# The small products of a recurrence regrouped among the matmuls of a dense network

**Trace summary.** The page is one execution under the profiler, slowest core; times in us unless marked ns, Lnnn a source line. Parts: engine busy times, 40 slices in busy tenths (PEclk is TensorE's granted clock), DMA queues, the critical chain, the costliest instruction groups (busy, mean ns, idle before and its releaser), DMA issues.

```text
span 1035.1 us, 25038 instructions
## 1 busy us (share of the span) xinstructions
PE 1020.3 (99%) x11070; PEld 843.4 (81%) x11070; DVE 586.4 (57%) x1118; ACT 442.9 (43%) x779; POOL 9.9 (1%) x19
## 2 busy tenths in 40 slices
PE   9999999999999999999999999999999999999998
PEld 5598888777777777777888888888888888888886
DVE  6878859778678777943466445244344353343322
ACT  7754644645545544553576433232232232232221
POOL 1000000000000000000000000000000000000000
PEclk9999999999999999999999999999999999999999
DMA  9203025013212402301502230210110110110101
GB/s 331 92 27 161 3 61 175 5 34 108 99 33 67 140 3 56 101 3 33 184 31 63 91 133 1 61 42 12 50 41 31 31 41 1 31 41 1 31 1 31
DMA packets 33371, 64.13 MB, mean 62 GB/s; under 512 B 3632, under 2 KB 21936, under 8 KB 31856
## 3 DMA queue, kind: packets, MB, share of 16 engines
q1 hardware_dynamic: 32816, 61.75, 19.0%
q10 hardware_dynamic: 448, 0.79, 0.3%
HBM read 49.12 MB, written 13.41 MB: 60 GB/s over the span
## 4 chain that ended last, share of the span: by engine, by line
PE 90%; DVE 4%; ACT 2%; DMA 2%; issue 1%; SPq 0%; ACTq 0%; DVEq 0%
PE bank L828 21%; PE hps L1492 19%; PE acc L1510 19%; PE acc L856 10%; PE hps L828 7%; PE hps L856 4%; PE acc L1538 2%; PE bank L1399 1%; PE bank L1418 1%; PE bank L1426 1%; PE bank L1370 1%; PE bank L1444 1%; PE bank L1461 1%; PE bank L1358 1%; DVE outer L1190 1%
## 5 line engine op out<-in xcount | busy, mean ns | idle before, releaser
L730 ACT ACTIVATE g<-bank 128x512 f32<-128x512 f32 x72 | 43.1, 599 | 241.0 <-PE bank L828 120.7
L1492 PE MATMUL hps<-xh,w1h 128*128 128x512 f32 (+1 forms) x336 | 127.7, 380 | 2.2 <-DVE g L1302 2.1
L1510 PE MATMUL acc<-g1h,w2h 128*128 128x512 f32 (+1 forms) x336 | 127.1, 378 | 0.4 <-issue 0.4
L1492 PE MATMUL hps<-xl,w1h 128*128 128x512 f32 (+1 forms) x336 | 122.0, 363 | 0.0
L1510 PE MATMUL acc<-g1l,w2h 128*128 128x512 f32 (+1 forms) x336 | 121.8, 363 | 0.0
L1510 PE MATMUL acc<-g1h,w2l 128*128 128x512 f32 (+1 forms) x336 | 121.8, 362 | 0.0
L1492 PE MATMUL hps<-xh,w1l 128*128 128x512 f32 (+1 forms) x336 | 121.8, 362 | 0.0
L1106 ACT ACTIVATE g1h<-g 128x512 fp32r<-128x512 f32 (+1 forms) x112 | 63.9, 571 | 128.5 <-DVE g L1302 114.7
L1097 ACT ACTIVATE g<-hps,half_c 128x512 f32<-128x512 f32 (+1 forms) x112 | 69.5, 621 | 68.1 <-PE hps L1492 66.8
L1310 DVE TENSOR_TENSOR g1l<-g,g1h 128x512 fp32r<-128x512 f32 (+1 forms) x112 | 68.4, 611 | 48.8 <-ACT g1h L1106 48.5
L1302 DVE SCALAR_TENSOR_TENSOR g<-hps,g 128x512 f32<-128x512 f32 (+1 forms) x112 | 68.2, 609 | 41.1 <-ACT g L1100 40.6
(11 more groups left out here) (239 smaller groups left out, 2033.3 us busy)
## 6 DMA issues: line engine op xcount, KB each, us to landing
kqT<-kq SPq DMA_DIRECT2D x11, 1024.0 KB, 7.3
v_in<-v SPq DMA_DIRECT2D x6, 768.0 KB, 5.4
k_in<-k SPq DMA_DIRECT2D x6, 768.0 KB, 5.5
x2d<-x2s SPq DMA_DIRECT2D x18, 256.0 KB, 5.5
x2t<-x2d SPq DMA_DIRECT2D x6, 768.0 KB, 5.1
y<-y_t SPq DMA_DIRECT2D x44, 96.0 KB, 2.2
x2d<-prob SPq DMA_DIRECT2D x20, 192.0 KB, 2.9
v_in<-x2d SPq DMA_DIRECT2D x10, 384.0 KB, 3.3
```

Source lines behind the costliest of these rows:

```text
L730: act.activation(silu[:, f % 2, :], gps[f % 2][:, :], ACT.Silu).then_inc(e_silu, 1)
L1492: last = pe.matmul(hps[f % 2][:, 0:WIDTH[n]], wt[:, kk, P * f:P * f + P], xx[:, kk, COLS[n]], start=(kk == 0 and e == 0), stop=(kk == KD - ...
L1510: last = pe.matmul(acc[j][:, 0:WIDTH[n]], wt[:, f, P * j:P * j + P], gg[:, f % 2, 0:WIDTH[n]], start=(f == 0 and e == 0), stop=(f == NF1 - ...
```

**Old kernel.**

| | before |
|---|---|
| median of three runs | 1037.28 us |
| the profiled execution, its own time | 1036.92 us |
| its span in the profile | 1035.1 us |
| PE busy | 1020.3 us (99%) |
| DVE busy | 586.4 us (57%) |
| ACT busy | 442.9 us (43%) |
| granted TensorE clock, mean | 0.999 |
| chain that ended last: PE, DVE, ACT, DMA | 90%, 4%, 2%, 2% |

**Task.**

```python
for t in range(S):                       # _attn_ref, k_n is k normed
    kt, vt, bt = (k_n[:, :, t], v[:, :, t], beta[:, :, t, None])
    y[:, :, t] = np.einsum('bhd,bhde->bhe', q[:, :, t], state)
    v_old = np.einsum('bhde,bhd->bhe', state, kt)
    state = state + bt[:, :, :, None] * np.einsum('bhd,bhe->bhde', kt, vt - v_old)
...
h = x @ w_in                             # _moe_ref
g = np.where(h >= 1, h, np.where(h <= -1, 0.0, (h + 1) ** 2 / 4))
x = g @ w_out
...
silu = gate * (1.0 / (1.0 + np.exp(-gate)))   # _moe2_ref, gate = xn @ w_gate, val = xn @ w_val
y = silu * val @ w_out
```

**Change tried.** From step 1 on, `groups` gives the order and the places of the step's products. In steps 1 to 4 a half has the places GQ with Z, X with GK of the next step, KS, U, QS with PU, KU; in the last step it has Z with Z and X with X for the two halves, GQ stays where it was, and the rest is as in the other steps. The prefixes `pe:` and `ev:` split a unit into TensorE's part and the eviction: the evictions of GK and `vn` (a scaling of the values on VectorE) come two weights of the list later than their product; the other evictions stay with their product. QS takes its matmuls in another order and signals when those of `m` = 1 are issued, with four of `m` = 0 behind the signal.

```diff
@@ -81,17 +81,28 @@
     return out + ([] if c else [(("vn", c, n), 9) for n in range(HALVES)])
 
 
-def solve(c):
-
-    out = [(kind, c, hf) for kind in ("up", "Z", "X") for hf in range(HALVES)]
-    if 0 < c < NSTEP - 1:
-        out += [("GK", c + 1, hf) for hf in range(HALVES)]
+def side(u, which):
+
+    if ":" not in u[0]:
+        return u
+    of, kind = u[0].split(":")
+    return (kind,) + u[1:] if of == which else ("none", 0, 0)
+
+
+def groups(c):
+
+    grams = 0 < c < NSTEP - 1
+    out = []
+    if grams:
+        for hf in range(HALVES):
+            out.append((3, [("GQ", c, hf), ("Z", c, hf)], []))
+            out.append((4, [("X", c, hf), ("pe:GK", c + 1, hf)], [("ev:GK", c + 1, hf), ("vn", c, hf)]))
+    else:
+        out.append((3, [("Z", c, 0), ("pe:Z", c, 1)], [("ev:Z", c, 1)]))
+        out.append((3, [("X", c, 0), ("pe:X", c, 1)], [("ev:X", c, 1), ("vn", c, 0), ("vn", c, 1)]))
+    for hf in range(HALVES):
+        out += [(3, g, []) for g in ([("KS", c, hf)], [("U", c, hf)], [("QS", c, hf), ("PU", c, hf)], [("KU", c, hf)])]
     return out
-
-
-def serial(c):
-
-    return [(kind, c, hf) for hf in range(HALVES) for kind in ("KS", "U", "QS", "PU", "KU")]
 
 
 NPIECE = NCHUNK * PIECES
@@ -151,6 +162,7 @@
 LEAD = 530
 DENSE = 480
 LAST = 0.91
+LATER = 2.0
 
 
 def next_body(k, left):
@@ -170,18 +182,18 @@
         if e == ("xd", k, 1):
             turned = at
     lead, last = (turned, LAST - 0.02) if k == 1 else (at, LAST)
-    us = solve(k) + serial(k)
-    if k == 1:
-        ev += [((done + 68 + 10 * hf) / total, ("GQ", k, hf)) for hf in range(HALVES)]
-    else:
+    if k == NSTEP - 1:
         ev += [(0.04 + 0.05 * hf, ("GQ", k, hf)) for hf in range(HALVES)]
-    begin = None
-    for n, u in enumerate(us):
-        ev.append((lead + (last - lead) * n / len(us), u))
-        if us[n - 1][0] == "X":
-            ev.append((lead + (last - lead) * (n + 0.5) / len(us), ("vn", k, us[n - 1][2])))
-        if u == ("GK", k + 1, HALVES - 1):
-            begin = max(at, lead + (last - lead) * (n + 1) / len(us))
+    gs = groups(k)
+    step = (last - lead) / sum(w for w, _, _ in gs)
+    begin, ev = None, ev + [(lead + n * 4 * step / HALVES, ("up", k, n)) for n in range(HALVES)]
+    lead += step
+    for w, units, later in gs:
+        ev += [(lead, u) for u in units]
+        ev += [(lead + LATER * step, u) for u in later]
+        lead += w * step
+        if later and later[0][0] == "ev:GK":
+            begin = max(at, lead)
     rest = []
     if k + 1 < NSTEP:
         at = begin
...
@@ -1419,16 +1434,21 @@
                                                      start=True, stop=True)
                             last.then_inc(p_u, 1)
                         elif kind == "QS":
-                            for h in range(H):
-                                for bp, m in BY_ROW_BP:
-                                    r, i = slice(C * bp, C * bp + D), NPAIR * hf + H * m + h
-                                    if c:
-                                        last = pe.matmul(bank_of(u, m ^ bp)[C * m:C * m + D, C * h:C * h + C], state[r, H * m + h, :],
-                                                         kqT[c % 2][r, 1, i, :], start=(h == 0), stop=False, skip_group_check=True)
-                                    else:
-                                        last = pe.matmul(bank_of(u, m ^ bp)[C * m:C * m + C, D * h:D * h + D], kqT[c % 2][r, 1, i, :],
-                                                         state[r, H * m + h, :], start=(h == 0), stop=False, skip_group_check=True)
-                            last.then_inc(p_qs, 1)
+                            for n in range(H + LAG):
+                                for m in (1, 0):
+                                    h = n if m else n - LAG
+                                    if not 0 <= h < H:
+                                        continue
+                                    for bp in range(BP):
+                                        r, i = slice(C * bp, C * bp + D), NPAIR * hf + H * m + h
+                                        if c:
+                                            last = pe.matmul(bank_of(u, m ^ bp)[C * m:C * m + D, C * h:C * h + C], state[r, H * m + h, :],
+                                                             kqT[c % 2][r, 1, i, :], start=(h == 0), stop=False, skip_group_check=True)
+                                        else:
+                                            last = pe.matmul(bank_of(u, m ^ bp)[C * m:C * m + C, D * h:D * h + D], kqT[c % 2][r, 1, i, :],
+                                                             state[r, H * m + h, :], start=(h == 0), stop=False, skip_group_check=True)
+                                    if m and h == H - 1:
+                                        last.then_inc(p_qs, 1)
                         elif kind == "PU":
 
                             pe.wait_ge(s_gq, quarter(c, hf, NQH - 1))
```

More of the change, by code:

```diff
@@ L232, in banks @@
     out, held, at = {}, [None] * NPSUM, 0
-    for u in [u for plan in PLANS for u in plan]:
+    for u in [side(u, "pe") for plan in PLANS for u in plan]:
         if u[0] in ("piece", "first"):
@@ L1134, in _ @@
                         for u in plan:
+                            u = side(u, "ev")
                             attention(u)
@@ L1338, in banks_free @@
                                         pe.wait_ge(s_xb, evictions(v, j))
+                    LAG = 2
                     BY_ROW_BP = ((0, 0), (1, 1), (0, 1), (1, 0))
@@ L1544, in _ @@
                         for u in plan:
+                            u = side(u, "pe")
                             attention(u)
```

**Outcome.** The edit cost 1.0% of the run time.

The change made the kernel slower: 1047.28 us (median; 1043.57 to 1054.28) against 1037.51 us before in the same comparison, a ratio of 1.0101 with a 95% interval of 1.0073 to 1.0129. I had forecast 1030.8 us.

What follows compares the result with a forecast made beforehand. The prediction took TensorE as the bound, busy 20.00 of 20 us. Joined pairs save 9.5 us, less 2 for waits at second products and 1 for returning waits: 6.5 us, giving 1030.8 us, range 1027 to 1035.

Steps and rivals of the forecast that it cites:

- TensorE bounds the stretch: In the stage that the change touches, TensorE is busy 20.00 of 20 us, VectorE 16.61; only TensorE's time can shrink.
- the stretch that I read: The profile window behind the claimed bound: TensorE busy 20.00 of 20 us, longest kind of wait in the kernel 2.1 us.
- a place on its own costs 0.34 us over its products: Where TensorE goes from wide matmuls to small ones and back: 0.10 + 0.13 + 0.11 = 0.34 us saved per joined pair.
- a joined product starts 0.01 to 0.02 us after the last record of the one before it: Where a small product follows another directly, nearly no time is lost, so a joined pair saves about 0.34 us.
- bank waits take another 0.05 to 0.1 us off: At the second product's head, bank waits and PU's wait for QS take this off each pair, 2 us in all.
- the new order inside QS costs nothing: The reordered matmuls inside QS were priced at nothing.
- the 7.5 that remained of 9.5: Saving from 28 joined pairs, 9.5 us at most, after 2 us off for waits at the second products' heads.
- A few waits come back, about 1 us: GQ's evictions move to where VectorE is busiest and three banks turn over faster, costing about 1 us.
- The slower case that I named: Bunched products and evictions starve over three banks, 16 us lost against 9.5 gained, ending near 1044; slower had chance 0.07.

**Why the prediction was wrong.**

**The main cause.** The change moved the evictions of the gram GK two places behind their product, and this, mostly in step 1, cost more than all that the joined places brought. With the evictions back at their product and nothing else altered, TensorE's order included, the kernel takes 1037.25 us instead of 1047.28 (ratio to the kernel before 0.9990 instead of 1.0101). GK is the gram of the keys for the next step; GQ, Z, X, KS, U, QS, PU and KU are the other small products of the attention. With only the scaling of the values left late it takes 1037.04 us, so it is the eviction, which holds two of the three banks, and not the scaling. In step 1 places are closest in time, as its tiles have 256 columns and their matmuls start 0.12 us apart: with step 1 alone in its old order the ratio is 1.0010, and with nothing late either it is 0.9990. Late evictions so cost 0.2% in steps 2 to 5, and most of the 1.1% in step 1, whose new order costs nothing that can be measured without them (1037.25 against 1037.05 us).

**How it costs.** In two ways of about the same size. The kernel with the evictions back has TensorE's instructions in the very order of the changed one, so the two traces can be laid side by side. Between 55 and 500 us TensorE's gaps are 12.9 us in the changed kernel and 7.1 with the evictions back. Of these 5.8 us, 2.6 are KS and GQ waiting for the gram's copy on ScalarE (1.7 and 0.9), and some 3 are stalls inside GK and Z for which the profile shows no wait. The stretches at 1.2 GHz instead of 2.4, the tail of the kernel left out, are 17.1 us against 6.8, which is worth about 5 us. Together that is nearly all of the 10.9 us between the two spans. In the four executions of the changed kernel the time goes with the clock: 1043.57, 1045.36, 1049.21 and 1054.28 us at mean granted clocks of 0.996, 0.995, 0.991 and 0.988, on average 0.9925; with the evictions back ten executions average 0.9967.

Against the kernel before, the balance of the profiled execution is: gaps of 6.2 us before and 12.9 after, so 6.7 more; about 8 for the clock, which before did not fall until the tail; about 3.5 less through joined places. That is some 11 us, where the span grew by 12.3; the last 1 us is not accounted for.

**The wait that would have stayed.** The new order of step 1 brings two waits of its own, whatever the place of the gram's eviction. X waits 1.6 to 1.8 us in the four traces that have this order. It ends 0.10 us behind Z's eviction on ScalarE, although the profile names GQ's on VectorE, which had ended 0.4 us before X started. Both evictions stand behind the same thing: VectorE copies parts of the inverse (L1255) until 111.5 us, then makes the network's `g`, then evicts GQ's bank, while ScalarE first waits for that `g` (`g1h`) and only then evicts Z. In the same traces the first wide matmuls of step 2's tile wait 1.0 and 0.6 us for their input, which is made from the attention's output. Neither wait is in the traces with step 1 in its old order.

**The prediction's steps, one by one.**

- That TensorE bounds the stretch: right for the stretch that I read, in step 2, and not where the loss fell. In step 1 of the kernel before (80 to 160 us) TensorE was busy for 73.9 of 80 us, which is 6.1 us idle, nearly all of its gaps, with VectorE near 18 of 20 at the start:

```profile
80.00:100.00 20.00, 18.56 (x257) 17.53 (x256) 18.00 (x48) 8.67 (x22) 0.00 (x0) 1.00 0.38 159
120.00:140.00 20.00, 17.18 (x548) 15.24 (x540) 13.10 (x29) 9.23 (x22) 0.00 (x0) 1.00 0.10 23
```

- That a place on its own costs 0.34 us over its products: right. From the starts in the trace, a wide matmul to the first small one takes 0.325 us, the last small one to the next wide 0.140 and that one to the one behind it 0.337, less two ordinary distances of 0.233.
- That a joined product starts 0.01 to 0.02 us after the last record of the one before it, and that bank waits take another 0.05 to 0.1 us off: too little. The head of Z behind GQ is 0.148 us, that of GK behind X 0.121, that of PU behind QS 0.213. Only where both products are of a kind (Z behind Z, X behind X in the last step) is it 0.045.
- That the new order inside QS costs nothing: wrong by itself, it costs 0.15 us (1.04 instead of 0.90 us from first to last start). QS with PU together so save nothing (0.34 - 0.21 - 0.15). Putting the old order back changed little, 1036.42 against 1037.05 us with overlapping intervals, since PU then waits 0.18 us for QS.
- So the saving was about 0.75 us a step and 3.5 us in all, not the 7.5 that remained of 9.5. With no late eviction and step 1 as before, which leaves 22 of the 28 pairs, the measured gain is 0.9 us of 1037.9 (0.1 to 2.0), where this counting gives some 2.4 (three QS that stand alone pay their 0.15 us too); the rest is open.
- "A few waits come back, about 1 us": this is the step that turned the sign. I counted idle time alone and by a guess. It was 6.7 us, and I left out that the clock falls behind such waits, about 8 us more. The late evictions stood in the diff; I noted them as part of the change and never laid them against the bank turn: GQ and Z, then X and GK, go through three banks, and KS needs a bank that GK has just filled.
- The slower case that I named (1044 us, products starving over three banks) had the right place and no price for the clock. I had blamed the bunching. Bunching alone is not it: with the evictions back, and every pair joined, nothing is lost. But it made the late evictions dearer. With the pairs pulled apart and the rest of the change kept the kernel takes 1045.05 us, 2.2 less than the changed one, although its 28 more places cost about 5 us by estimate; in its trace the gaps fell from 12.9 to 9.1 us and the low stretches from 17.1 to 6.8.

The Trainium skill, "Perfetto Trace Analysis", section "Optimization Strategy", says that gaps that recur on the engine that should be saturated can mean too little PSUM for what comes next. The waits of KS and GQ for `gram` in the trace after are such gaps (four, 2.6 us together). Here the number of banks was not what had to change: with the same three banks and the evictions back at their product all four are gone.

**What stays open.** Moving the work on VectorE behind which X waits in step 1 was not tried. By the times above, an earlier eviction of GQ alone would not have let X start sooner, and one of Z alone only 0.3 us sooner. Nor is it shown why TensorE stalled inside GK in step 2 and inside Z in step 3, for 1.1 and 2.1 us. Stalls of 1 us or more inside these two products appear in the two traces that have joined places and late evictions in these steps, and in none of the others, whose longest is 0.4 us. The section on the hardware has what the trace shows of them.

**What to carry to other kernels.**

Where a tight ring of PSUM banks feeds a saturated TensorE, the eviction's place in the order of the evicting engine is as much part of the schedule as the matmul's: follow each bank from product to eviction to next product before moving either. Price a wait on TensorE by what it may do to the clock, not by its length alone: here some 6.7 us of added gaps came with about 8 us of lost clock. Look at the stage where the places are densest, not at a full one. And count what a joined place costs at its seam: of the 0.34 us that joining saves, 0.12 to 0.15 us went at a change of shape and 0.21 where PU follows QS.

**What the runs showed of the hardware.**

In the changed kernel TensorE's clock fell to 1.2 GHz behind gaps of 1.4 to 2.1 us (once two gaps, of 1.0 and 0.6) in a stretch otherwise nearly full, and came back after 3.4 or 6.8 us. Not every gap did it. Behind X's wait of 1.6 to 1.8 us the clock fell in all four traces that have it. Behind a stall of 1.4 us inside QS it did not fall in the changed kernel and did with nothing late. Behind the gaps of 1.0 and 0.6 us it fell in two traces of four. The shortest single gap with a fall behind it is the 1.2 us inside Z of the run with step 1 in its old order. With the same kernel the mean clock differed from run to run (0.988 to 0.996).

TensorE also stalls in the middle of a row of small matmuls, with no semaphore to wait for. In the changed kernel one such stall cuts Z before its last record:

```profile
285.08 0.74 PE L1393 MATMUL bank<-tt,gram 32*32 32x32 f32 x63
...
287.87 0.21 PE L1393 MATMUL bank<-tt,gram 32*32 32x32 f32 x1 [2.06 <-issue]
288.01 0.80 PE L1512 MATMUL hps<-xh,w1h 128*128 128x512 f32 x1
```

In that stretch (285 to 287 us) the only DMA packet is one of 16 KB on the queue that carries instructions:

```profile
DMA packets 1, 0.02 MB, mean 8 GB/s; under 512 B 0, under 2 KB 0, under 8 KB 0
...
q8 instruction: 1, 0.02, 4.4%
```

By its record it began at 285.12, 0.7 us before the modelled end of the last matmul ahead of the stall, and took 1.41 us. The three other stalls of this kind in the same trace and in that of before (inside QS at 148 and 143 us, inside GK at 209 us) begin likewise 1.0 to 1.3 us after the start of such a packet. That TensorE ran out of fetched instructions fits this; it was not tested. Against it as a full account: each trace has some 55 such packets between 100 and 500 us and at most three such stalls, and a shorter one of 0.4 us inside GK, with nothing late, has no packet near it.
